# Masking the last two pairs of heads on VectorE instead of GpSimd

**Profiler page.** One profiled execution on the slowest core, in us unless ns is written; L12 is line 12 of the kernel. 1 busy time (PEld: TensorE's weight loads), 2 busy tenths in 40 slices (PEclk: granted clock), 3 DMA queues, 4 the chain that ended last, 5 costly groups with the idle time before them and its releaser, 6 DMA issues.

```text
span 434.5 us, 8823 instructions
## 1 busy us (share of the span) xinstructions
PE 391.9 (90%) x2813; PEld 339.5 (78%) x2813; DVE 284.7 (66%) x1401; ACT 240.5 (55%) x436; POOL 238.0 (55%) x233
## 2 busy tenths in 40 slices
PE   7867978888799899898798999999999999999993
PEld 7534657676687687787687889979999999999692
DVE  4999999899999999999999966502121212122110
ACT  3534578887898889898689883133121212141330
POOL 4333499799899999999899815302020202020310
PEclk9956559999999999999999999999999999999997
DMA  5330330060150240332100107969999676688400
GB/s 122 76 79 0 110 100 2 0 177 5 24 158 2 56 125 3 114 110 75 27 2 2 28 2 274 399 232 272 401 353 351 225 259 231 245 278 262 157 23 22
DMA packets 56355, 58.46 MB, mean 135 GB/s; under 512 B 37102, under 2 KB 37102, under 8 KB 56304
## 3 DMA queue, kind: packets, MB, share of 16 engines
q1 hardware_dynamic: 52912, 52.81, 38.1%
q0 software_dynamic: 2176, 4.73, 2.9%
q10 hardware_dynamic: 1216, 0.30, 0.3%
HBM read 45.99 MB, written 13.92 MB: 138 GB/s over the span
## 4 chain that ended last, share of the span: by engine, by line
PE 42%; POOL 6%; issue 2%; ACT 1%; DVE 1%; POOLq 0%; DVEq 0%; ACTq 0%
PE ps_s L1005 16%; PE ps_s L1023 11%; PE ps_o L766 4%; PE ps_o L980 3%; POOL probs L542 3%; POOL rest L537 2%; PE ps_t L877 2%; PE ps_t L728 2%; PE ps_o L957 2%; PE ps_t L933 1%; PE ps_o L945 1%; ACT pT L1112 1%; DVE next L1300 0%; ACT probs L1094 0%; DVE left L1279 0%
## 5 line engine op out<-in xcount | busy, mean ns | idle before, releaser
L537 POOL TENSOR_TENSOR rest<-below,scores 128x576 f32<-128x576 f32 x69 | 96.0, 1409 | 34.0 <-DVE below L1319 34.0
L766 PE MATMUL ps_o<-v_aug,pT 128*128 128x128 f32 (+2 forms) x800 | 100.8, 275 | 0.0
L766 PEld LDWEIGHTS ps_o<-v_aug,pT 128*128 128x128 f32 (+1 forms) x800 | 94.0, 181 | 1.3 <-issue 1.3
L542 POOL TENSOR_TENSOR probs<-scores,probs 128x576 f32<-128x576 f32 x66 | 93.2, 1430 | 0.5 <-ACT probs L1088 0.5
L1220 ACT ACTIVATE scores<-ps_s 128x288 f32<-128x288 f32 x64 | 26.3, 410 | 99.9 <-PE ps_s L1005 99.9
L1254 DVE MAX8 cand<-scores 128x8 f32<-128x96 f32 x432 | 72.1, 241 | 2.1 <-ACT scores L1062 2.1
L728 PE MATMUL ps_t<-ident,probs 128*128 128x128 f32 x360 | 54.6, 283 | 19.9 <-ACT pT L1112 13.8
L728 PEld LDWEIGHTS ps_t<-ident,probs 128*128 128x128 f32 x360 | 39.3, 142 | 34.9 <-issue 19.6
L1005 PE MATMUL ps_s<-scores 128*128 128x188 f32 (+5 forms) x448 | 64.8, 302 | 0.0
L618 POOL DMA_INDIRECT out_dram<-yo,numbers x15 | 13.7, 916 | 92.4 <-DVE yo L1601 90.8
L1005 PEld LDWEIGHTS ps_s<-scores 128*128 128x128 f32 x448 | 62.8, 191 | 1.0 <-issue 0.7
(11 more groups left out here) (169 smaller groups left out, 403.1 us busy)
## 6 DMA issues: line engine op xcount, KB each, us to landing
w_sb<-in_moe_w_dram SPq DMA_DIRECT2D x9, 2048.0 KB, 9.9
scores<-in_moe_w_dram SPq DMA_DIRECT2D x7, 2048.0 KB, 10.4
dispatched<-empty SPq DMA_DIRECT2D x18, 257.0 KB, 3.4
scores<-dispatched SPq DMA_DIRECT2D x21, 192.8 KB, 3.4
out_dram<-empty SPq DMA_DIRECT2D x9, 256.0 KB, 2.8
q_nat<-in_q_dram SPq DMA_DIRECT2D x16, 128.0 KB, 2.3
v_aug<-in_v_dram SPq DMA_DIRECT2D x16, 128.0 KB, 2.3
k_nat<-in_k_dram SPq DMA_DIRECT2D x14, 128.0 KB, 2.3
```

Source lines behind the costliest of these rows:

```text
L537: nc.gpsimd.tensor_tensor(rest[:, n % 3, :], below[:, n % 3, :], score_tile(n), ALU.mult).then_inc(rest_ready, 1)
L542: nc.gpsimd.tensor_tensor(probs[:, n % PROBS, 0:S], score_tile(n), probs[:, n % PROBS, 0:S], ALU.subtract).then_inc(masked_ready, 1)
L766: last = nc.tensor.matmul(dst, lhs, v_aug[:, g % 2, c, h, 0:width], start=(c == 0), stop=(c == TT - 1))
```

**Starting point.**

- median of 3 runs: 438.29 us (437.9 to 438.42)
- the profiled execution's own time: 436.23 us
- its span: 434.5 us
- busy: TensorE, VectorE, ScalarE, GpSimd: 391.9, 284.7, 240.5, 238.0 us
- mean granted TensorE clock: 0.951 of full speed
- line 537, GpSimd `rest` products: 69, mean 1409 ns
- line 542, GpSimd masks: 66, mean 1430 ns
- lines 1088 and 1094, ScalarE's two passes: 66 each, mean 775 and 772 ns

**Reference program.**

```python
# q, k, v: batch 2, heads 8, sequence 576, head dimension 64
scores = (q @ k.T) / sqrt(64)
kth = np.partition(scores, -32, axis=-1)[..., -32:-31]     # 32nd largest of each row
scores = np.where(scores >= kth, scores, -1e9)
attn = softmax(scores)
x = (attn @ v)                                             # 1152 tokens x 512
expert = argmax(x @ w_gate)                                # 8 experts, capacity 288
out = gate * (relu(x @ w1[expert]) @ w2[expert])           # w1: 512x1024, w2: 1024x512
```

**Change tried.**

```diff
-    CUT = ALL - 6
+    CUT = 3 * ENDING
...
-                if m < GROUPS - 1:
-                    push_down(3 * m)
-                    push_down(3 * m + 1)
-                due = 3 * (m - 3) if m <= ENDING + 1 else min(4 * (m - ENDING) + 3 * ENDING - 9, CUT - 1)
+                push_down(3 * m)
+                push_down(3 * m + 1)
+                due = 3 * (m - 3) if m <= ENDING + 1 else min(4 * (m - ENDING) + 3 * ENDING - 9, CUT)
                 if masked < due:
                     mask(masked)
-                if m < GROUPS - 1:
-                    push_down(3 * m + 2)
+                push_down(3 * m + 2)
...
             pick(CHECKS - 1)
-            for n in range(masked, CUT):
-                mask(n)
...
             def search_rest(m):
                 for j in range(3):
                     n = 3 * m + j
                     t = n % TILES
+                    if m == GROUPS - 1 and j > 0:
+                        late_cut(CUT + 5 + j)
...
-                if m == GROUPS:
-                    push_down_last()
+                if m == GROUPS - 1:
+                    late_cut(CUT + 2)
+                    late_cut(CUT + 3)
                 if m > 0:
                     search_rest(m - 1)
                 if m == GROUPS:
                     recheck(CHECKS - 2, count_bad(CHECKS - 2))
+                    late_cut(CUT + 8)
                 if m < GROUPS:
                     mark_below(m)
+                if m == GROUPS - 2:
+                    late_cut(CUT)
+                    late_cut(CUT + 1)
+                if m == GROUPS - 1:
+                    late_cut(CUT + 4)
+                    late_cut(CUT + 5)
                 if m > 0 and ends_check(m - 1):
                     sum_picked(check_of(3 * m - 3))
                     find_bad(check_of(3 * m - 3))
+            late_cut(CUT + 9)
             normalise(PAIRS - 2, 0)
-            late_cut(CUT)
-            late_cut(CUT + 1)
+            late_cut(CUT + 10)
+            late_cut(CUT + 11)
+            recheck(CHECKS - 1, count_bad(CHECKS - 1))
+            late_cut(CUT + 12)
             normalise(PAIRS - 2, 1)
+            late_cut(CUT + 13)
             dve.wait_ge(consts_ready, 12)
             choose_experts(0)
-            late_cut(CUT + 2)
-            recheck(CHECKS - 1, count_bad(CHECKS - 1))
+            late_cut(CUT + 14)
             assign_slots(0)
-            late_cut(CUT + 3)
-            late_cut(CUT + 4)
-            late_cut(CUT + 5)
+            late_cut(CUT + 15)
+            late_cut(CUT + 16)
+            late_cut(CUT + 17)
             normalise(PAIRS - 1, 0)
             lift_lead()
-            dve.wait_ge(masked_ready, 2 * HELD)
+            dve.wait_ge(masked_ready, CUT)
```

More of the change, by code:

```diff
@@ L1282, in bounds @@
                     bounded[j] = done[j]
[L1284 to L1290, removed]
             def search_rest(m):
```

**Predicted.** Before: GpSimd's masks and products to about 236 us, then TensorE and ScalarE's copies; after: VectorE's queue releases tiles. 246.5 + 28 = 274.5 for attention's end, about 3.8 later; 438.3 + 3.8 = 442.1 us, range 439.0 to 445.5.

**Effect.** Slower: a run takes 1.6% more time than it did.

The kernel became slower: 444.06 us (median of 6 runs, 443.27 to 445.05) against 437.83 us (6 runs of the kernel before beside it, 435.77 to 438.42). The ratio is 1.016, 95% interval 1.0135 to 1.0184. The execution of before that was profiled took 436.23 us, 1.6 us less than its median, and the one after took 444.01 us; differences between these two traces (434.5 and 442.3 us of span) are therefore somewhat larger than the 6.2 us between the medians.

The account below looks back on a forecast made before the run.

Parts of the forecast that it names:

- Who releases the tiles: VectorE, hardly idle, gains 5 us of work around tiles 54 to 58; its queue order now releases the tiles to TensorE.
- Moving the last three products to GpSimd: VectorE's three products, 4.87 us in all, go to GpSimd, against 12 added cuts of 0.82 us on VectorE.
- Tile 58 at 246.5 instead of 239.9: Tile 58 waits for group 23: 10.6 us from 232.30, four cuts ahead at about 0.75 and one more for itself.
- 28 us from there to the end of attention: TensorE from tile 58: 14 tiles 23.2, two tail tiles 1.1 more each, head with logits 1.7, first copy 0.9.
- The way to the other side: VectorE's groups shorten without GpSimd's masks, tile 58 is released by 242, kernel ends at 437.3 us; chance of faster 0.12.
- Passes through to the end: Behind attention the chain is TensorE's, so attention's delay of about 3.8 us reaches the kernel's end.

**Why the prediction was right, and where its sum was short.**

The main cause of the measured 6.2 us is that VectorE, full already, was made to release tiles 54 to 59 to TensorE, and its longer queue released them late: tile 58's transposes started 20.8 us after tile 53's instead of 13.2, which is 7.6 of the 7.9 us that attention took longer from tile 53 on. With those six tiles masked on GpSimd again, and the rest of the change kept, the kernel took 437.37 us, 0.9986 of before (0.9962 to 1.001). The forecast was slower by 3.8 us, to 442.1 us in a range of 439.0 to 445.5, for this reason; 444.06 us was measured.

- **Who releases the tiles.** The forecast said that VectorE hardly idles in this stretch, gains 5 us of work, and that the order of its queue then sets when TensorE gets its tiles. Right: from 228 to 248 us VectorE was busy 19.7 of 20 us in both traces, while GpSimd's time fell from 19.1 to 9.2 and ScalarE's from 18.6 to 7.5. The change relieved two engines and put the work on the one that had no room for it.
- **Moving the last three products to GpSimd.** The forecast counted it as 4.9 us saved on VectorE, to be set against the cuts. By itself it did nothing (437.76 us, 1.0001 of before), since VectorE then waited for GpSimd. With the cuts, VectorE's busy time over the whole span rose by 6.7 us and not by 5.
- **Tile 58 at 246.5 instead of 239.9.** Right in mechanism, 0.9 us short: it came at 247.4. The sum took 0.75 us for each cut. Two cuts took 1.53 us where GpSimd was idle and 2.73 us beside its products; the forecast named that as possible but left it out of the sum.
- **28 us from there to the end of attention.** The forecast had this stretch shrink from 30.8 us, because ScalarE would no longer hold TensorE. It took 31.1 us. ScalarE did let go: from tile 58 on the only wait for it that is marked is one of 0.19 us. But the forecast took TensorE at full speed, and the lower level of its clock followed the waits of 3.8 and 2.1 us: tile 59's five transposes took 1.27 us instead of 0.71. With small matmuls in those waits the clock stayed up and the same stretch took 29.7 us, so the clock is 1.4 us of it. The other 1.7 us were work left out of the count or counted as if TensorE never had to restart: tile 57's weighted values (about 1.1 us), which stand behind tile 58's transposes, the router's ranks (about 0.5 us), and the first matmuls after a wait. These two terms, 0.9 and 3.1 us, are the whole 4.0 us by which the trace's 7.8 us exceed the forecast's 3.8; the medians differ by less, since the profiled execution of before lay 1.6 us below its median.
- **The way to the other side.** The forecast's rival had VectorE's groups of three tiles shorten once GpSimd's masks are gone. They did not: the last group (tiles 69 to 71) took 10.6 us of VectorE's queue from its candidates to its marks in both traces, the two cuts inside it left aside.
- **Passes through to the end.** Right: 163.8 us from the end of attention to the end of the span in both traces.
- **Not foreseen: the next steps of the queue.** The forecast saw only the tiles' release. With the cuts moved up by half a group of three tiles in VectorE's queue, tile 58 came at 240.7 and the kernel still took 443.46 us (1.0077 to 1.0202 of before), because TensorE then waited 3.5 us for head 12, which VectorE normalises behind the cuts, and again for the choice of experts, which follows in the same queue. With both heads and the choice of experts moved up as well, on the same work, it took 439.66 us (1.0015 to 1.0069). So about two thirds of the 6.2 us are the order of VectorE's queue and some 2 us are left. In its trace they lie ahead of the choice of experts, which came 33.1 us after tile 53 instead of 30.8; from it to the end of attention both kernels took 13.2 us. With the cuts alone moved up, taking half of the columns in twelve of them shortened attention by 3.8 us, so there the work itself counts; that the last 2 us are all work was not tried by itself.

VectorE's cuts and GpSimd's products slow each other: the cuts beside the products took 1.37 us on average instead of 0.77, and the products lost too, while `MAX8` with its one input took the same time either way (three in 2.06 us, at 227.8 us beside GpSimd's masks before, and at 227.7 us beside an idle GpSimd after). The Trainium skill, page "SBUF — State Buffer", section "SBUF: two separate sides", says that a VectorE instruction with two inputs in SBUF and a GpSimd instruction that reads SBUF lock each other out for a whole instruction. The trace agrees in kind, though not to the full length: two cuts and three products took 5.17 us together, and 1.53 + 4.14 = 5.67 us when they ran apart.

**What to carry to other kernels.**

Before work is moved to another engine, ask which engine releases the next one, not which is busiest in total: here GpSimd and ScalarE gave up 18.6 us and the kernel lost 6.2, because the engine that got the work was full and everything TensorE waits for stands in its one queue. When such a queue must take more, order it by when each consumer needs the step, the small ones (a head to be normalised, a choice to be made) as well as the large, and move only work that the next engine doesn't need at once: with GpSimd masking up to tile 59 and VectorE cutting from 60 on, the kernel took 437.37 us, as before, so that share of the move was free, but it won nothing either. A wait put into TensorE's stream may cost more than its length, since the clock can fall behind it: here 1.4 us on top.

**What the runs showed of the hardware.**

GpSimd's products lose as well when VectorE's cuts run beside them. GpSimd's timeline, three products after the change, beside the cuts, and with the cuts moved away from them:

```profile
230.66 5.17 POOL L537 TENSOR_TENSOR rest<-below,scores 128x576 f32<-128x576 f32 x3
```

```profile
234.16 4.14 POOL L537 TENSOR_TENSOR rest<-below,scores 128x576 f32<-128x576 f32 x3 [0.37 <-DVE below L1309]
```

In the first case two cuts overlap the products and both engines lose, 1.0 us here and 1.2 us on VectorE.

Almost the same wait for tile 58 was followed by different clocks in two executions: after 3.38 us with the cuts alone moved up, the next transposes took 0.71 us for five matmuls; after 3.40 us with the heads moved up too, 1.27 us. From tile 58's transposes to the end of its weighted values, the same work took 4.7 us in the one and 6.3 us in the other. About 1.6 us between two traces can therefore be the clock's doing alone. Whether it reaches the end is another matter: here it went into a later wait for the choice of experts, while with tiles 54 to 59 masked on GpSimd the lower level came after that wait, and the rest of attention took 14.9 us instead of 13.2.

In the kernel after, the granted clock was 0.51 of full speed from 239 to 241.5 us, and ten matmuls took 2.34 us there, against 1.28 us at 1.00. The Trainium skill, page "TensorE: Matmul & The Clock Gate", section "What's actually happening", names two levels, 1.2 and 2.4 GHz; these times are in line with them.
